# Another order for the lead-in of an attention and two-layer MoE kernel on one core: queues, engines, masks and warm-ups

## Chip, cores and metric

One NeuronCore of a Trainium2 chip. The metric is the device time of one execution of the whole program in microseconds (us), the median over runs.

## The reference

The input q, k, v is 4 batches x 8 heads x 576 tokens x 64. Attention is computed twice and added: once on queries, keys and values averaged over groups of 4 tokens (144 x 144 scores), its rows repeated 4 times, and once locally, each token with those less than 4 away. Two feed-forward stages follow. Cut to what matters:

```python
out_d = sm_attn(q_d, k_d, v_d)                 # means over 4 tokens, 144 x 144
out_up = np.repeat(out_d, factor, axis=2)
mask = np.abs(pos[:, None] - pos[None, :]) < factor
scores = np.where(mask, scale * np.matmul(q, k.transpose(0, 1, 3, 2)), -1000000000.0)
out_local = np.matmul(softmax(scores), v)
x = (out_up + out_local)                       # as 2304 x 512
h = x @ w_in                                   # 512 -> 2048
g = h * np.clip(h + 3.0, 0.0, 6.0) / 6.0
x = g @ w_out                                  # 2048 -> 512
h = np.maximum(np.maximum(x @ w1, x @ w2), x @ w3)   # 512 -> 768
out = h @ w_out2
```

## The kernel before

**Pairs.** Attention goes by pairs of heads n = 0 to 15, four to a batch. Pairs 0 to 3, batch 0, make up the lead-in, about the first 50 us. Pairs 4 to 15 are woven into the first feed-forward stage by "slots". Each matrix of that stage is split in a high and a low part, and three matmuls (`three`, L885 to L887) stand for one product.

**Steps of a pair.** TensorE transposes queries and keys (`turn_q` L904, L906; `turn_k` L914, L920); ScalarE copies them out of PSUM (`copy_q`, `copy_k`). `scores_local` (L939, L947) first lays the mask into PSUM with a matmul of `maskb` (bfloat16) against `identb`, then adds the scores; VectorE takes maximum and difference (`max_masked` L1589, `sub_masked` L1599), ScalarE the exponential (`exp_local` L1238), VectorE sum and reciprocal (`inverse_local` L1617 to L1623), GpSimd multiplies (`norm_local` L780). The averaged branch: sums over 4 tokens on VectorE (`pool_qk` L1526, L1533), `scores_down` L964, `max_down` L1609, `exp_down` L1251, `inverse_down`, `norm_down` on GpSimd (L790). Then `turn_local` L977 and `turn_down` L991 transpose the weights, ScalarE copies them (`copy_local`, `copy_turned`), GpSimd has summed the values (`sum_v` L761, L769), and `values_down` L1002 and `values_local` L1025 multiply. `put_x` (L1647) on VectorE adds both branches into x, and `split_high` (ScalarE, L1289) and `split_low` (VectorE, L1656) split it.

**First feed-forward stage.** Steps s = 0 to 79: five chunks of tokens (three of 512 and two of 384) by 16 slices of 128 hidden columns. `hidden(s)` multiplies x with a slice of w_in in four parts of three matmuls each; `gate_relu` (ScalarE L1319), `gate` (VectorE L1688), `gate_high` (ScalarE L1325) and `gate_low` (VectorE L1695) make the gated value, and `add_out(s)` multiplies it with w_out. The weights of slice f are loaded by SP (`load_w1`, L590 w_in, L591 w_out), split by ScalarE (`high_w1` L1294) and by GpSimd (`low_w1` L798, four subtractions: two for w_in, two for w_out). In chunk 0 `hidden(f)` waits until `low_w1(f)` is complete.

**What sets the order.** Everything is written out by hand. Each engine runs its own list in order, and semaphores tie the lists together; a wait holds all that follows in the same list. Loads are issued by SP's queue and, for the first few, by ScalarE's. GpSimd first makes the identity (`ident`), then two masks of 10 tiles each: `mask_raw`, in lp of the third pair's work tiles (L737 to L749), from which ScalarE makes `maskb` (L1400), and `mask`, for pairs 4 to 15. `keep_warm` (L894) is idle multiplication of the identity's bits into a PSUM bank that nobody reads: 30, 14, 8, 4 and 12 times in the lead-in. After it the loop over s calls, on TensorE, `hidden(s + 1)` for s >= 2, the attention of slot 2s, `add_out(s)`, and the attention of slot 2s + 1. Pair 4 starts at slot 0: `scores_local` in slot 1, `scores_down` in slot 2, the transposes in slot 5, the values in slot 6; GpSimd has `norm_local` in slot 2 and `norm_down` in slot 3.

Of the kernel before, what the change touches and what calls it, by code (L numbers as in the profile page):

```python
# [13 lines left out]
P = 128  # L14
# [47 lines left out]
def attention_moe_kernel(  # L62
# [43 lines left out]
    def at_tile(h, i):  # L106


        x, t = next((x, t) for x in range(2) for t in range(TPH) if tile_of(h, x, t) == i)
        block, rows = divmod(TPH * h + t, 2)  # L110
        assert rows == (i >= LOWER[h])
        return block, rows, x

# [138 lines left out]
    with ExitStack() as ctx:  # L252
# [62 lines left out]
        mask_raw = work_c.lp  # L315
# [82 lines left out]
        s_mraw = sem("s_mraw")  # L398
# [8 lines left out]
        s_w1 = sem("s_w1")  # L407
        s_tqk = sem("s_tqk")
# [93 lines left out]
        def _(sp):  # L502
# [148 lines left out]

# [69 lines left out]
        def _(pool):  # L721
# [12 lines left out]
            def lay_mask(m, edge_of, done, fill):  # L734


                chain(g.memset(m[:], 0.0))  # L737
                for i in range(2):
                    rows = m[i * KW:(i + 1) * KW].rearrange("p a t w -> p (a t) w")

                    chain(g.affine_select(out=rows, in_=rows, compare_op=ALU.is_ge, fill=fill, base=0,
                                          pattern=[[0, 2 * TPH], [1, KW]], channel_multiplier=-1))
                    chain(g.affine_select(out=rows, in_=rows, compare_op=ALU.is_ge, fill=fill, base=2 * HALO,
                                          pattern=[[0, 2 * TPH], [-1, KW]], channel_multiplier=1))
                for h in range(2):
                    for i, base, way in ((0, -HALO, 1), (NT - 1, S - 1 + HALO - QW * (NT - 1), -1)):
                        x, t = next((x, t) for x in range(2) for t in range(TPH) if tile_of(h, x, t) == i)
                        edge = edge_of(h, x, t)
                        g.affine_select(out=edge, in_=edge, compare_op=ALU.is_ge, fill=fill, base=base,  # L749
                                        pattern=[[way, KW]], channel_multiplier=0).then_inc(done, 1)  # L750

                pool.wait_ge(done, 4)

            lay_mask(mask_raw, lambda h, x, t: mask_raw[h * KW:(h + 1) * KW, x, t, :], s_mraw, NEG)
# [1214 lines left out]
```

## Time and profile before

| | |
|---|---|
| median of 3 runs | 773.63 us (773.39 to 774.57) |
| the profiled execution | 774.09 us, of which the span is 772.3 |
| TensorE busy | 756.3 us (98%) |
| VectorE, ScalarE, GpSimd busy | 435.1, 285.7, 221.0 us |
| granted TensorE clock, mean | 0.998 |

The span goes from the first to the last instruction. Busy times of different engines overlap, and a weight load of TensorE runs beside its matmuls. A row of the order of time gives start, duration and instruction, and in brackets how long the engine stood idle before it and what released it. Times in rows count from the start of the span.

### The profile page before, as it was taken

To read this page: it belongs to the slowest core of one execution; us is meant where nothing else is said; L and a number is where in the kernel's file an instruction comes from. 1 tells how busy PE (TensorE), PEld (TensorE's weight loads), DVE (VectorE), ACT (ScalarE), POOL (GpSimd) and SP (SyncE) were. 2 spreads that over 40 slices of the span, in tenths; PEclk is the share of its full clock that TensorE was granted. 3 is DMA by queue.
4 is the path that set the end of the run, shared out by engine and by line. 5 is a ranking of instruction groups with operands and counts; after the bars stand their busy time and mean duration, and the time that the engine had idled before them with its cause. 6 is when DMAs were issued, how large, how long until landed. Compare 5 with 4: busy or idle time off the path is not lost.

```text
span 772.3 us, 13368 instructions
## 1 busy us (share of the span) xinstructions
PE 756.3 (98%) x5254; PEld 670.6 (87%) x5254; DVE 435.1 (56%) x822; ACT 285.7 (37%) x623; POOL 221.0 (29%) x280
## 2 busy tenths in 40 slices
PE   7889999999999999999999999999999999999998
PEld 5667777878888788778999999999989999899996
DVE  5866676367556646653556756266771656535650
ACT  4845544343343334334444435222241221412211
POOL 7864866321122022201247650022200111011110
PEclk9999999999999999999999999999999999999999
DMA  9994633223302331301436886787014750137202
GB/s 182 190 235 101 157 64 65 48 70 64 64 18 47 84 83 21 61 18 56 177 115 260 306 330 215 255 344 257 30 41 130 279 192 1 56 123 279 103 2 81
DMA packets 123851, 100.48 MB, mean 130 GB/s; under 512 B 89996, under 2 KB 108428, under 8 KB 123788
## 3 DMA queue, kind: packets, MB, share of 16 engines
q1 hardware_dynamic: 121108, 98.75, 42.1%
q10 hardware_dynamic: 2680, 0.89, 0.6%
q8 instruction: 41, 0.67, 0.4%
q14 instruction: 22, 0.18, 0.1%
HBM read 73.66 MB, written 25.95 MB: 129 GB/s over the span
## 4 chain that ended last, share of the span: by engine, by line
PE 89%; DVE 4%; POOL 3%; ACT 1%; DMA 1%; issue 1%; SPq 1%; DVEq 0%; POOLq 0%
PE bank L885 28%; PE bank L886 27%; PE bank L887 27%; PE bank L1025 1%; PE bank L1002 1%; PE bank L991 1%; DMA k_nat_c<-in_k_dram 1%; PE bank L947 1%; PE bank L964 1%; PE bank L977 1%; POOL w L798 1%; POOL dp_a L790 1%; SPq L519 0%; ACT dp_a L1251 0%; ACT rg L1319 0%
## 5 line engine op out<-in xcount | busy, mean ns | idle before, releaser
L885 PE MATMUL bank<-xo,wt 128*128 128x384 f32 x378 | 126.3, 334 | 0.0
L887 PE MATMUL bank<-xo,wt 128*128 128x384 f32 x378 | 126.3, 334 | 0.0
L886 PE MATMUL bank<-xo,wt 128*128 128x384 f32 x378 | 126.3, 334 | 0.0
L1688 DVE SCALAR_TENSOR_TENSOR rg<-rg,bank 128x512 f32<-128x512 f32 (+1 forms) x80 | 50.5, 632 | 127.1 <-ACT rg L1319 126.8
L885 PE MATMUL bank<-xs,w 128*128 128x512 f32 (+1 forms) x320 | 120.9, 378 | 0.9 <-DVE xs L1656 0.9
L885 PE MATMUL bank<-gs,w 128*128 128x512 f32 (+1 forms) x320 | 120.4, 376 | 0.6 <-DVE y L1702 0.5
L887 PE MATMUL bank<-xs,w 128*128 128x512 f32 (+1 forms) x320 | 118.0, 369 | 0.0
L886 PE MATMUL bank<-xs,w 128*128 128x512 f32 (+1 forms) x320 | 117.9, 368 | 0.0
L886 PE MATMUL bank<-gs,w 128*128 128x512 f32 (+1 forms) x320 | 117.7, 368 | 0.0
L887 PE MATMUL bank<-gs,w 128*128 128x512 f32 (+1 forms) x320 | 117.6, 368 | 0.0
L1319 ACT ACTIVATE rg<-bank,half 128x512 f32<-128x512 f32 (+1 forms) x80 | 51.5, 644 | 150.1 <-PE bank L887 150.1
L1695 DVE TENSOR_TENSOR gs<-rg,gs 128x512 fp32r<-128x512 f32 (+1 forms) x80 | 59.2, 740 | 33.2 <-ACT gs L1325 33.0
L885 PEld LDWEIGHTS bank<-xo,wt 128*128 128x128 f32 x378 | 70.9, 188 | 0.1
L886 PEld LDWEIGHTS bank<-xo,wt 128*128 128x128 f32 x378 | 70.9, 188 | 0.1
L887 PEld LDWEIGHTS bank<-xo,wt 128*128 128x128 f32 x378 | 70.9, 188 | 0.0
L885 PEld LDWEIGHTS bank<-gs,w 128*128 128x128 f32 x320 | 60.0, 188 | 10.9 <-issue 2.5
L885 PEld LDWEIGHTS bank<-xs,w 128*128 128x128 f32 x320 | 60.3, 188 | 10.4 <-POOL w L798 1.7
L887 PEld LDWEIGHTS bank<-xs,w 128*128 128x128 f32 x320 | 60.2, 188 | 7.9
L887 PEld LDWEIGHTS bank<-gs,w 128*128 128x128 f32 x320 | 60.1, 188 | 7.8
L886 PEld LDWEIGHTS bank<-xs,w 128*128 128x128 f32 x320 | 60.4, 189 | 6.8
L886 PEld LDWEIGHTS bank<-gs,w 128*128 128x128 f32 x320 | 60.1, 188 | 6.6
L1325 ACT ACTIVATE gs<-rg 128x512 fp32r<-128x512 f32 (+1 forms) x80 | 47.0, 587 | 42.0 <-DVE rg L1688 42.0
(252 smaller groups left out, 1137.2 us busy)
## 6 DMA issues: line engine op xcount, KB each, us to landing
wt<-t_scratch SPq DMA_DIRECT2D x19, 1792.0 KB, 7.6
t_scratch<-ph SPq DMA_DIRECT2D x9, 896.0 KB, 3.6
t_scratch<-pl SPq DMA_DIRECT2D x9, 896.0 KB, 5.7
b_raw<-in_moe_w_dram SPq DMA_DIRECT2D x9, 512.0 KB, 4.0
xr<-x_scratch SPq DMA_DIRECT2D x3, 1536.0 KB, 10.0
out_dram<-o_sb SPq DMA_DIRECT2D x18, 256.0 KB, 2.0
w_raw<-in_moe_w_in_dram SPq DMA_DIRECT2D x16, 256.0 KB, 3.9
w_raw<-in_moe_w_out_dram SPq DMA_DIRECT2D x16, 256.0 KB, 4.9
```

Source lines behind the costliest of these rows:

```text
L790: mine = g.tensor_tensor(dp[:, a:b], dp[:, a:b], t.dinv[:, a:b].unsqueeze(2).to_broadcast([DT, b - a, SD]), ALU.mult)
L798: mine = g.tensor_tensor(w1[:, f, 1, 2 * i:2 * i + 2], w1_raw[f][:, 2 * i:2 * i + 2], w1[:, f, 0, 2 * i:2 * i + 2].bitcast(F32), ALU.subtract)
L885: mm(dst, w[0], m[0], start=start, stop=False, skip_group_check=True)
L886: mm(dst, w[0], m[1], start=False, stop=False, skip_group_check=True)
L887: return mm(dst, w[1], m[0], start=False, stop=stop, skip_group_check=True)
L947: mine = mm(dst[x * KW:(x + 1) * KW, i * KW:(i + 1) * KW], t.qT[rows, a:a + KW], t.kT[rows, a:a + KW], start=n >= PAIRS, stop=True, skip_g ...
L964: mine = mm(dst[0:DT, i * SD:(i + 1) * SD], t.qd[rows, i * DT:(i + 1) * DT], t.kd[rows, :], start=True, stop=True)
L977: mine = nc.tensor.transpose(dst, lp[:, i * P:(i + 1) * P], ident[:])
L1319: fn(gated(s), hidden_bank(s)[:, 0:n], ACT.Relu, bias=half[:, 0:1], scale=1.0 / 6.0).then_inc(s_relu, 1)
L1325: fn(gs[:, s % 2, 0, 0:n], gated(s), ACT.Copy).then_inc(s_gh, 1)
L1688: vec.scalar_tensor_tensor(out=gated(s), in0=gated(s), scalar=1.0, in1=hidden_bank(s)[:, 0:n], op0=ALU.min, op1=ALU.mult).then_inc(s_g, 1)
L1695: vec.tensor_tensor(gs[:, s % 2, 1, 0:n], gated(s), gs[:, s % 2, 0, 0:n].bitcast(F32), ALU.subtract).then_inc(s_gl, 1)
```

## The change

It reorders the lead-in on every engine and both queues, and edits four things beside:

- Masks: GpSimd makes three tiles of bands (plain, first tile, last tile) in place of two masks of ten tiles. ScalarE copies `mask` from them, one broadcast copy and four edges; VectorE makes `maskb`, scaled, in the same five pieces.
- `keep_warm` multiplies a tile of zeros (`still`) that VectorE sets first, so it no longer waits for the identity; counts are 20, 8, 4, 8, 4 and 8.
- The third pair's keys are issued on ScalarE's queue, the first pair's values on SP's.
- `low_w1` signals after its w_in half (s_w1, for `hidden`) and again after its w_out half (s_w1o, for `add_out`).

In the loop over s, GpSimd does `low_w1(s + 3)` after both slots, and in step 1 TensorE does `add_out(1)` ahead of slot 2, VectorE `gate_low(2)` and ScalarE `gate_high(2)` ahead of it. The diff, cut:

```diff
-        mask_raw = work_c.lp
+        bands = work_c.lp[:, 0, 0:3]
+        still = work("still", [P, 2 * P], BF16)
...
             load_q(2)
-            load_k(2)
+            load_v4(0)
             load_vb(0)
             load_v4(1)
-            load_vb(1)
-            load_v4(2)
             load_q(3)
             load_k(3)
+            load_v4(2)
+            load_v4(3)
+            load_w1(0)
+            load_vb(1)
             load_vb(2)
-            load_w1(0)
-            load_v4(3)
+            load_w1(1)
             load_vb(3)
-            load_w1(1)
             load_w1(2)
...
-            lay_mask(mask_raw, lambda h, x, t: mask_raw[h * KW:(h + 1) * KW, x, t, :], s_mraw, NEG)
-            lay_mask(mask, lambda h, x, t: mask[x * KW:(x + 1) * KW, h, t, :], s_mask, NEG_RAW)
+            chain(g.memset(bands[:], 0.0))
+            for i in range(2):
+                rows = bands[i * KW:(i + 1) * KW]
+                chain(g.affine_select(out=rows, in_=rows, compare_op=ALU.is_ge, fill=NEG_RAW, base=0,
+                                      pattern=[[0, 3], [1, KW]], channel_multiplier=-1))
+                chain(g.affine_select(out=rows, in_=rows, compare_op=ALU.is_ge, fill=NEG_RAW, base=2 * HALO,
+                                      pattern=[[0, 3], [-1, KW]], channel_multiplier=1))
+            for i, base, way in ((1, -HALO, 1), (2, S - 1 + HALO - QW * (NT - 1), -1)):
+                mine = g.affine_select(out=bands[:, i], in_=bands[:, i], compare_op=ALU.is_ge, fill=NEG_RAW, base=base,
+                                       pattern=[[way, KW]], channel_multiplier=0)
+                mine.then_inc(s_bands, 1)
...
             for s in range(STEPS):
                 attend(2 * s)
+                attend(2 * s + 1)
                 if s + 3 < F1:
                     low_w1(s + 3)
-                attend(2 * s + 1)
...
-            idle = ident[:].bitcast(mybir.dt.bfloat16)
+            idle = still[:]
...
                 pe.wait_ge(s_gl, s + 1)
+                if c == 0:
+                    pe.wait_ge(s_w1o, f + 1)
...
+            pe.wait_ge(s_still, 1)
+            keep_warm(20)
             pe.wait_ge(s_ident, 1)
-            keep_warm(30)
             turn_q(0)
             turn_k(0)
+            scores_local(0)
             turn_q(1)
-            scores_local(0)
             turn_k(1)
             turn_q(2)
+            scores_down(0)
+            turn_k(2)
             scores_local(1)
-            turn_k(2)
-            scores_down(0)
             scores_local(2)
...
-                attend(2 * s)
+                if s != 1:
+                    attend(2 * s)
...
                 add_out(s)
+                if s == 1:
+                    attend(2 * s)
                 attend(2 * s + 1)
...
             load_k(1)
-            load_v4(0)
+            load_k(2)
+            act.wait_ge(s_bands, 2)
+            fn(mask[:].rearrange("p h t w -> p (h t) w"), bands[:, 0].unsqueeze(1).to_broadcast([P, 2 * TPH, KW]),
+               ACT.Copy).then_inc(s_mask, 1)
+            act.wait_ge(s_mask, 1)
+            for head, side, at, end_of in ENDS:
+                rows = slice(side * KW, (side + 1) * KW)
+                fn(mask[rows, head, at], bands[rows, end_of], ACT.Copy).then_inc(s_mask, 1)
             act.wait_ge(s_zero, 1)
-            act.wait_ge(s_mraw, 4)
-            fn(maskb[:], mask_raw[:], ACT.Copy).then_inc(s_mb, 1)
...
             max_masked(0)
             sub_masked(0)
-            pool_qk(1)
+            pool_q(1)
+            pool_k(1)
+            inverse_local(0)
             max_down(0)
-            inverse_local(0)
             max_masked(1)
+            sub_masked(1)
             inverse_down(0)
-            sub_masked(1)
```

Late in the lead-in VectorE had put_x(2), put_x(3), split_low(2), split_low(3) in this order, and now has put_x(2), split_low(2), put_x(3), split_low(3).

TensorE, from the transposes of the first pair on (names _a, _b, _c are pairs 0, 1, 2). Before:

```order
L914 MATMUL bank<-ident,k_nat_a 128x96 x4
L920 MATMUL bank<-ident,k_nat_a 128x96 x2
L904 MATMUL bank<-ident,q_nat_b 128x96 x5
L906 MATMUL bank<-ident,q_nat_b 128x96
L939 MATMUL bank<-maskb,identb 64x320 x4
L947 MATMUL bank<-kT_a,qT_a 64x64 x20
L914 MATMUL bank<-ident,k_nat_b 128x96 x4
L920 MATMUL bank<-ident,k_nat_b 128x96 x2
```

and with the change:

```order
L920 MATMUL bank<-ident,k_nat_a 128x96 x4
L926 MATMUL bank<-ident,k_nat_a 128x96 x2
L945 MATMUL bank<-maskb,identb 64x320 x4
L953 MATMUL bank<-kT_a,qT_a 64x64 x20
L910 MATMUL bank<-ident,q_nat_b 128x96 x5
L912 MATMUL bank<-ident,q_nat_b 128x96
L920 MATMUL bank<-ident,k_nat_b 128x96 x4
L926 MATMUL bank<-ident,k_nat_b 128x96 x2
L910 MATMUL bank<-ident,q_nat_c 128x96 x5
L912 MATMUL bank<-ident,q_nat_c 128x96
L970 MATMUL bank<-kd_a,qd_a 72x144 x4
L920 MATMUL bank<-ident,k_nat_c 128x96 x4
```

The first local scores moved ahead of the second queries, and the first averaged scores (kd_a, qd_a) ahead of the third keys.

GpSimd, from the last edge of its masks to the values of the fourth pair. Before:

```order
L749 AFFINE_SELECT mask<-mask 64x64 x4
L761 TENSOR_TENSOR v_a<-v_a 72x4x128
L769 TENSOR_TENSOR vd_a<-v_a 72x256
L780 TENSOR_TENSOR lp_a<-lp_a,linv_a 128x320 x2
L790 TENSOR_TENSOR dp_a<-dp_a,dinv_a 72x288 x2
L761 TENSOR_TENSOR v_b<-v_b 72x4x128
L769 TENSOR_TENSOR vd_b<-v_b 72x256
L761 TENSOR_TENSOR v_c<-v_c 72x4x128
L769 TENSOR_TENSOR vd_c<-v_c 72x256
L780 TENSOR_TENSOR lp_b<-lp_b,linv_b 128x320 x2
L790 TENSOR_TENSOR dp_b<-dp_b,dinv_b 72x288 x2
L780 TENSOR_TENSOR lp_c<-lp_c,linv_c 128x320 x2
```

and with the change:

```order
L753 AFFINE_SELECT lp_c<-lp_c 128x64 x2
L780 TENSOR_TENSOR lp_a<-lp_a,linv_a 128x320 x2
L761 TENSOR_TENSOR v_a<-v_a 72x4x128
L769 TENSOR_TENSOR vd_a<-v_a 72x256
L790 TENSOR_TENSOR dp_a<-dp_a,dinv_a 72x288 x2
L780 TENSOR_TENSOR lp_b<-lp_b,linv_b 128x320 x2
L761 TENSOR_TENSOR v_b<-v_b 72x4x128
L769 TENSOR_TENSOR vd_b<-v_b 72x256
L790 TENSOR_TENSOR dp_b<-dp_b,dinv_b 72x288 x2
L761 TENSOR_TENSOR v_c<-v_c 72x4x128
L769 TENSOR_TENSOR vd_c<-v_c 72x256
L780 TENSOR_TENSOR lp_c<-lp_c,linv_c 128x320 x2
```

Each pair's norm_local (lp) now stands ahead of its own sum of values (v, vd), and not behind one or two of them.

## Rows read from the trace of the kernel before

**Rows 1.** busy time of each engine in stretches: length, then busy us of each engine (count), clock, DMA

```profile
0.00:51.84 51.84, 42.38 (x604) 32.81 (x605) 33.59 (x93) 29.83 (x86) 40.25 (x62) 0.97 0.94 201
...
120.00:772.30 652.30, 648.68 (x4143) 586.73 (x4139) 357.39 (x647) 221.21 (x462) 137.14 (x162) 1.00 0.38 127
```

**Rows 2.** TensorE's keep_warm alone (L894), from its first to 51.84 us

```profile
1.52:51.84 50.32, 10.43 (x68) 7.23 (x68) 0.97 0.97 207
```

**Rows 3.** TensorE in order of time: start, us, instruction, [idle before <-releaser]

```profile
1.52 4.78 PE L894 MATMUL bank<-ident 128*128 128x256 bf16 x30 [1.52 <-POOL ident L731]
...
11.12 0.63 PE L904 MATMUL bank<-ident,q_nat_c 96*128 96x96 f32 x5 [0.69 <-DMA q_nat_c<-in_q_dram]
...
13.33 0.55 PE L914 MATMUL bank<-ident,k_nat_c 96*128 96x96 f32 x4 [0.66 <-DMA k_nat_c<-in_k_dram]
...
13.98 0.71 PE L964 MATMUL bank<-kd_a,qd_a 64*72 64x144 f32 x8
...
51.84 0.39 PE L885 MATMUL bank<-gs,w 128*128 128x512 f32 x1
```

**Rows 4.** ScalarE and its queue (ACTq) in order of time

```profile
2.93 0.91 ACTq L1389 DMA_DIRECT2D v_a<-in_v_dram  x1
...
6.89 0.74 ACT L1400 ACTIVATE maskb<-lp_c 128x640 bf16<-128x640 f32 x1 [3.58 <-POOL lp_c L749]
7.53 0.55 ACT L1221 ACTIVATE qT_a<-bank 128x480 f32<-128x480 f32 x1
...
44.79 0.63 ACT L1289 ACTIVATE xs<-x 128x512 fp32r<-128x512 f32 x1 [1.03 <-DVE x L1647]
```

**Rows 5.** VectorE in order of time

```profile
14.74 0.82 DVE L1609 TENSOR_REDUCE dnm_a<-bank 72x2 f32<-72x288 f32 x2 [1.75 <-PE bank L964]
...
26.23 0.84 DVE L1656 TENSOR_TENSOR xs<-x,xs 128x512 fp32r<-128x512 f32 x1
...
44.79 2.71 DVE L1656 TENSOR_TENSOR xs<-x,xs 128x512 fp32r<-128x512 f32 x2
...
50.72 0.69 DVE L1695 TENSOR_TENSOR gs<-rg,gs 128x512 fp32r<-128x512 f32 x1 [0.70 <-ACT gs L1325]
...
58.75 0.68 DVE L1688 SCALAR_TENSOR_TENSOR rg<-rg,bank 128x512 f32<-128x512 f32 x1
```

**Rows 6.** GpSimd in order of time

```profile
4.95 0.78 POOL L743 TENSOR_SCALAR_AFFINE_SELECT lp_c<-lp_c 64x640 f32<-64x640 f32 x1
5.87 0.92 POOL L749 TENSOR_SCALAR_AFFINE_SELECT lp_c<-lp_c 64x64 f32<-64x64 f32 x4
...
16.82 1.40 POOL L780 TENSOR_TENSOR lp_a<-lp_a,linv_a 128x320 f32<-128x320 f32 x2 [2.24 <-DVE linv_a L1623]
...
30.61 1.27 POOL L761 TENSOR_TENSOR v_d<-v_d 72x512 f32<-72x512 f32 x1 [2.29 <-DMA v_d<-in_v_dram]
...
63.62 2.83 POOL L798 TENSOR_TENSOR w<-w_raw,w 128x256 fp32r<-128x256 f32 x4 [0.46 <-ACT w L1294]
```

**Rows 7.** GpSimd's busy time from sum_v(0) to norm_down(3)

```profile
12.52:39.73 27.21, 22.07 (x29) 0.94 0.92 187
```

**Rows 8.** SyncE's queue in order of time

```profile
4.51 2.60 SPq L545 DMA_DIRECT2D k_nat_c<-in_k_dram  x2
...
24.45 0.84 SPq L528 DMA_DIRECT2D v_d<-in_v_dram  x2
```

**Rows 9.** DMA issues until 60 us: KB each, median us to landing

```profile
w_raw<-in_moe_w_out_dram SPq DMA_DIRECT2D x12, 256.0 KB, 5.1
```

**Rows 10.** TensorE in order of time, after 51.84 us

```profile
57.26 0.71 PE L964 MATMUL bank<-kd_a,qd_a 64*72 64x144 f32 x8 [1.45 <-DVE lp_a L1565]
...
68.19 0.69 PE L991 MATMUL bank<-ident,dp_a 72*72 72x72 f32 x8 [0.86 <-POOL dp_a L790]
...
116.34 0.69 PE L991 MATMUL bank<-ident,dp_a 72*72 72x72 f32 x8 [0.51 <-POOL dp_a L790]
```

**Rows 11.** TensorE busy, granted clock, DMA share and GB/s in one microsecond

```profile
37.00:38.00 1.00, 1.00 (x3) 0.50 1.06 170
```

More of the change, by code:

```diff
@@ L112, in at_tile @@
         return block, rows, x
+    ENDS = [(h, x, t, 1 + i // (NT - 1)) for h in range(2) for i in (0, NT - 1) for x in range(2) for t in range(TPH)
+            if tile_of(h, x, t) == i]
     J = 6
@@ L407, in attention_moe_kernel @@
         s_w1 = sem("s_w1")
+        s_w1o = sem("s_w1o")
         s_tqk = sem("s_tqk")
@@ L799, in low_w1 @@
                                            w1[:, f, 0, 2 * i:2 * i + 2].bitcast(F32), ALU.subtract)
-                if pieces[-1] == 3:
-                    mine.then_inc(s_w1, 1)
+                    if i == 1:
+                        mine.then_inc(s_w1, 1)
+                    if i == 3:
+                        mine.then_inc(s_w1o, 1)
             def attend(slot):
@@ L810, in attend @@
                         norm_down(n)
+            norm_local(0)
             sum_v(0)
-            norm_local(0)
             norm_down(0)
+            norm_local(1)
             sum_v(1)
+            norm_down(1)
             sum_v(2)
-            norm_local(1)
-            norm_down(1)
             norm_local(2)
@@ L1762, in low_x2 @@
                 vec.tensor_tensor(xo[i][:, 1], src, xo[i][:, 0].bitcast(F32), ALU.subtract).then_inc(s_xol, 1)
+            vec.memset(still[:], 0.0).then_inc(s_still, 1)
             vec.memset(half[:], 0.5).then_inc(s_half, 1)
@@ L1776, in _ @@
             vec.tensor_copy(identb[:], ident[:]).then_inc(s_idb, 1)
+            dve.wait_ge(s_bands, 2)
+            vec.tensor_scalar(maskb[:].rearrange("p x t w -> p (x t) w"),
+                              bands[:, 0].unsqueeze(1).to_broadcast([P, 2 * TPH, KW]), SCALE, None,
+                              ALU.mult).then_inc(s_mb, 1)
+            dve.wait_ge(s_mb, 1)
+            for head, side, at, end_of in ENDS:
+                rows = slice(head * KW, (head + 1) * KW)
+                vec.tensor_scalar(maskb[rows, side, at], bands[rows, end_of], SCALE, None, ALU.mult).then_inc(s_mb, 1)
             dve.wait_ge(s_zero, 1)
-            pool_qk(0)
+            pool_q(0)
+            pool_k(0)
             max_masked(0)
             sub_masked(0)
-            pool_qk(1)
+            pool_q(1)
+            pool_k(1)
+            inverse_local(0)
             max_down(0)
-            inverse_local(0)
             max_masked(1)
+            sub_masked(1)
             inverse_down(0)
-            sub_masked(1)
-            pool_qk(2)
+            pool_q(2)
+            inverse_local(1)
+            max_down(1)
+            pool_k(2)
             max_masked(2)
-            max_down(1)
             sub_masked(2)
-            inverse_local(1)
+            inverse_down(1)
             put_x(0)
-            inverse_down(1)
             inverse_local(2)
+            max_down(2)
             split_low(0, 0, 0)
-            max_down(2)
-            pool_qk(3)
+            pool_q(3)
             max_masked(3)
+            pool_k(3)
             inverse_down(2)
```

103 lines of the change are left out of this document (50 added, 53 removed).

## The prediction

> **What bounds the kernel now.** I read the busy time by stretch first [rows 1]. After 120 us TensorE is busy for 648.7 of 652.3 us: nothing of the change can be repaid there. In the first 51.84 us it is busy for 42.4 us, and 10.4 us of that are the idle multiplications of keep_warm, 68 of them [rows 2]. So what can be won lies before 51.84 us, the start of the first add_out, plus the few short stops until 120 us. I call that start T0. After it only real work is left, so each microsecond by which T0 comes earlier is one off the end, unless a later stop grows.
>
> Next, TensorE's order of time in the lead-in [rows 3]. Third queries and third keys start at 11.12 and 13.33, each after a wait for a landing; scores_down(0) at 13.98 stands behind them. T0 is 51.84. The next view is what the other engines did. ScalarE's first copy of queries starts at 7.53, because the mask copy (6.89) ahead of it waited for GpSimd [rows 4]. VectorE waited 1.75 us for scores_down(0) before max_down(0) [rows 5]. GpSimd normalised the first pair only from 16.82 (2.24 us idle, waiting for VectorE), and stood 2.29 us until the fourth values landed, at 30.61 [rows 6]. Between 12.52 and 39.73, the end of norm_down(3), it is busy for 22.07 of 27.21 us [rows 7]: two stops apart it is full. So in the lead-in TensorE is not the bound: GpSimd and VectorE are, in turns, with the landings feeding them.
>
> **The change part by part.**
>
> *Masks.* Before, GpSimd lays two masks of ten tiles, one after the other; the first is done at 6.79. A select on 64x640 takes 0.78 us, one on 64x64 0.92 / 4 = 0.23 [rows 6]. Linear between them, 64x192 is an estimated 0.35, and with the 0.14 that lies between one select's end and the next's start (4.95 + 0.78 to 5.87) the four selects take 2.0 us, the memset 0.35, the two edges 0.5: the bands are ready about 4.4, 2.4 us earlier. The copies that replace them are new. ScalarE's mask costs one 128x640 copy (0.74 as the old one [rows 4]) and four small ones, estimated at 0.2 each: done at 6.1. VectorE's maskb has no row; it lies between 0.35 (half the ScalarE copy) and 0.8 plus the four edges, so it ends between 5.3 and 6.1, while VectorE has nothing else to do. Hence copy_q(0) starts at 6.1 in place of 7.53: 1.4 us earlier. The first queries and keys are no bound: before, they had landed when keep_warm (thirty, from 1.52, 4.78 us [rows 3]) ended, and twenty from about 1.0 end before 5.
>
> *Third keys on ScalarE's queue.* They take the place of the first values there (the first of two issues is 0.91 us, at 2.93 [rows 4]), and SP, which spent 2.60 us issuing them [rows 8], issues the values in their stead. The bytes in flight stay the same. If issuing on ScalarE's queue costs what SP paid, ScalarE is free at 2.93 + 2.60 = 5.5 and not at some 4.7, and the copies shift by 0.9; I take 0, since the nearest row is that queue's own, and keep 0.9 as an end. The keys land with the third queries, which bound them: about 11.3, not 13.3.
>
> *Scores before the third keys.* Now scores_local(0) stands ahead of the second queries, and scores_down(0) ahead of the third keys but still behind the third queries (11.12), so it starts at 11.65 in place of 13.98. inverse_local(0) also moves ahead of max_down(0). The first reciprocal, which let GpSimd start at 16.82, comes earlier by 1.4 (copies), 1.75 (VectorE's stop) and 0.8 (max_down(0) [rows 5]): 4.0 us, at 12.85.
>
> *GpSimd.* It starts norm_local(0) at 12.85 and puts sum_v(0) behind it, 1.27 us [rows 6] and a second addition half as wide, an estimated 0.7; before, this lay in its idle time: 2.0 lost of the 4.0. The fourth values are issued ahead of the three bands' loads, near 18.5 and not at 24.45 [rows 8], so the stop of 2.29 us goes. What is late next is VectorE's reciprocal for norm_down(1) and norm_local(2); I allow 0.3. Sum for norm_down(3): 4.0 - 2.0 + 2.3 - 0.3 = 4.0 us earlier, at 35.7. The queues must keep up. Exchanging the items in SP's present times, I put the second weights' issue near 27; they land 5.1 us later at the median of their kind [rows 9], near 32, and ScalarE wants them near 33: a microsecond of cover. The first weights are issued 3 us earlier than before and have more.
>
> *The end of the lead-in.* turn_down(3), values and put_x(3) follow norm_down(3): put_x(3) ends at 40.75, not at 44.75. Before, both last splits lay behind it, 2.71 us for the two [rows 5]; now split_low(2) precedes it. After it stand one split_high, 0.63 [rows 4], and one split_low. Here a rate has to be chosen. The split at 26.23 took 0.84, the last two 1.36 each while GpSimd subtracted weights without a break [rows 5]. In the new order low_w1(2) runs beside split_low(3), so I take 1.36. The Trainium skill, page "SBUF — State Buffer", in the practical consequences on the shared GpSimd and Vector port, says that a VectorE instruction with two SBUF inputs contends with a GpSimd instruction that reads SBUF, the one fully waiting for the other. By that rule the denser packing here gives part of its gain back, 0.5 us at the last split against the free rate, and the rows' 1.36 against 0.84 agree. So the last split ends at 40.75 + 2.0 = 42.75. Before, from the end of the last split (44.79 + 2.71 = 47.50) to the end of the first gate_low (50.72 + 0.69 = 51.41), which add_out(0) needs, it was 3.9 us [rows 5]. In the new order that gives 42.75 + 3.9 = 46.65, and the fifteen matmuls left from hidden(0)'s last part on, 15 x 0.23 = 3.5 us by the spacing before T0, fit within it. T0 moves from 51.84 to 46.65: **5.2 us**. Removed warm-ups are not added to this, since they filled stops that other engines set.
>
> *After T0.* add_out(1) now precedes scores_down(4), so the 1.45 us stop for the masked scores is covered [rows 10]. But gate(2) still stands behind the three masking steps on VectorE and ended at 58.75 + 0.68 [rows 5], 7.6 after T0, while TensorE now reaches hidden(3), which waits for it, some 7.1 after T0 (24 matmuls and two small groups): I give 0.5 back. norm_down(4) moves ahead of low_w1(4), 2.83 us [rows 6], so the 0.86 stop goes [rows 10]; but hidden(4) then waits for the first half of that low_w1, 1.4 us behind norm_down, and TensorE's turn_down needs only 0.69: the stop largely comes back (1.05 with latency). Of the third stop of this kind, 0.51 at 116.34, nothing speaks against all of it going, as weights lie steps ahead there. Sum: 1.45 - 0.5 + 0.86 - 1.05 + 0.5 = 1.25; ends 0 and 2.8.
>
> *Semaphore and order edits elsewhere* (s_w1 after the first half, s_w1o before add_out) only relax waits; no cost.
>
> **Sum.** 5.2 + 1.2 = 6.4 us. The profiled execution took 774.09 us (span 772.3); 0.46 above the median of the runs, 773.63. The forecast against that median is 767.2 us, 767.7 against the profiled one. Ends of the case itself: issuing on ScalarE's queue slow (0.9), GpSimd waiting at more joins (1), nothing after T0 (1.2) give 770.3; a free last split (0.5), no loss at joins (0.3), all stops after T0 gone (1.5) give 764.9.
>
> **The rivals.**
>
> *A stretch at the half clock.* Before, after a stop of 2 us, the granted clock was 0.50, as in the microsecond shown, from 35 to 38 us [rows 11], that is 1.2 of 2.4 GHz. With 52 warm-ups for 68, and between 8.3 and 11.6 us only transposes and a wait for the third queries, it can fall in a new place. One stretch like that costs at most half of 3.5 us, 1.7: 768.9 us. For it: that thin stretch. Against: before, 7 to 14 us was thin too, at 1.00.
>
> *Landings.* The second weights, or band values now loaded behind the first weights, come late. Each late microsecond is one of ScalarE's order and then GpSimd's; 2 us gives 769.2. Against: a landing takes about 5 us [rows 9], and all but the second weights have more cover than a microsecond.
>
> *The gain is eaten.* The lead-in is bound by the sum of VectorE's work and the old waits only change names: T0 within 1 us of today. 773. Against: the stops of 1.75 [rows 5], 2.24 and 2.29 us [rows 6] are real, and the new order takes away what each waited for.
>
> *Slower.* The clock again, but to stay: if the thinner stream of the new order holds TensorE at 1.2 GHz not for one stretch but from 11 us to the end of the lead-in, the 20 us or more of real work there take up to twice that. The point from which it decides is some 13 us of busy time at the half level (13 / 2 = the 6.4 gained); 20 us give 773.6 - 6.4 + 10 = 777.2. Against: before recovered within 4 us although its stop was the longest.
>
> **How the numbers follow.** Forecast case 0.73, half-clock stretch 0.12, landings 0.08, eaten 0.04, slower 0.03. A measurement of this kernel tells about 0.2%, 1.5 us, from no change. The range 764.6 to 770.8 holds the forecast's own ends and the first two rivals' times, and leaves out eaten, slower and mishaps that add up. Faster 0.94; same 0.03; slower 0.03.
>
> **What would show it.** Right: the first copy of queries near 6.1; scores_down(0) near 11.7; GpSimd's first norm_local near 12.9, without a stop of over 1 us to norm_down(3) at about 35.7; last split_low ended near 42.8; T0 near 46.7; no stop for masked scores before scores_down(4), but short ones before hidden(3) and hidden(4). Wrong: the third keys still landing at 13; a granted clock under 1 after 5 us; T0 beyond 49; or a stretch after 120 us that differs by over 0.5 us.

## The result and the profile after

| | before | changed |
|---|---|---|
| median of 9 runs each | 773.63 us (771.70 to 774.77) | 770.78 us (769.34 to 772.09) |
| ratio | | 0.9963 (0.9950 to 0.9976) |
| the profiled execution | 774.09, span 772.3 | 769.99, span 768.2 |
| mean granted TensorE clock in it | 0.998 | 1.000 |

The changed kernel is 2.85 us faster; 6.4 was forecast. The nine runs lie at 769.3 to 770.0 us where their mean granted clock is 1.000 (four of them), and at 770.8 to 772.1 where it is 0.998 to 0.993 (five). The profiled execution is of the first kind. So there are two questions: why the time at full clock is 769.6 and not 767, and what the clock takes in the others. I call a stretch in which the granted clock reads 0.50 (1.2 of 2.4 GHz) one at half clock.

Busy time of each engine in stretches, changed kernel, columns as in [rows 1]:

```profile
0.00:51.84 51.84, 42.68 (x601) 32.01 (x601) 35.93 (x105) 32.76 (x93) 33.99 (x52) 1.00 0.97 209
...
70.00:120.00 50.00, 50.00 (x399) 39.98 (x398) 31.42 (x62) 26.48 (x54) 31.80 (x42) 1.00 0.45 96
120.00:768.20 648.20, 644.14 (x4082) 582.98 (x4080) 353.31 (x640) 218.74 (x458) 134.33 (x160) 1.00 0.39 127
```

From 120 us on TensorE idles for 4.1 us, against 3.6 before [rows 1]: half a microsecond was lost there. All that was won is ahead of it. ScalarE and its queue in order of time, answering to [rows 4]:

```profile
2.93 1.06 ACTq L1401 DMA_DIRECT2D k_nat_c<-in_k_dram  x1
...
4.02 1.48 ACTq L1401 DMA_DIRECT2D k_nat_c<-in_k_dram  x1
5.54 0.74 ACT L1411 ACTIVATE mask<-lp_c 128x640 f32<-128x640 f32 x1 [2.23 <-issue]
6.31 1.09 ACT L1416 ACTIVATE mask<-lp_c 64x64 f32<-64x64 f32 x4
7.42 0.57 ACT L1239 ACTIVATE qT_a<-bank 128x480 f32<-128x480 f32 x1
```

This is the first place to look at. The bands are ready at 4.23 (4.4 forecast), but ScalarE is issuing the third keys until 5.50 ("issue": it waited for no semaphore), then copies the mask, then four edges for 1.09 us. The first copy of queries starts at 7.42, where before it was 7.53 [rows 4]: the earlier bands were worth a tenth of a microsecond. TensorE, answering to [rows 3]:

```profile
1.05 3.75 PE L900 MATMUL bank<-still 128*128 128x256 bf16 x20 [1.05 <-DVE still L1790]
5.65 0.60 PE L910 MATMUL bank<-ident,q_nat_a 96*128 96x96 f32 x5 [0.85 <-DMA q_nat_a<-in_q_dram]
...
8.79 0.33 PE L945 MATMUL bank<-maskb,identb 64*64 64x320 bf16 x4 [1.93 <-ACT kT_a L1250]
...
11.80 0.71 PE L970 MATMUL bank<-kd_a,qd_a 64*72 64x144 f32 x8
12.61 0.55 PE L920 MATMUL bank<-ident,k_nat_c 96*128 96x96 f32 x4
```

TensorE stands 0.85 us for the landing of the first queries, and then 1.93 us for ScalarE's copies, a stop that was not there. The averaged scores come at 11.80 (13.98 before), as they no longer stand behind the third keys. GpSimd and VectorE, answering to [rows 5, 6]:

```profile
14.18 1.40 POOL L780 TENSOR_TENSOR lp_a<-lp_a,linv_a 128x320 f32<-128x320 f32 x2 [9.95 <-DVE linv_a L1646]
15.55 1.26 POOL L761 TENSOR_TENSOR v_a<-v_a 72x512 f32<-72x512 f32 x1
...
35.51 1.74 POOL L790 TENSOR_TENSOR dp_a<-dp_a,dinv_a 72x288 f32<-72x288 f32 x2
```

```profile
41.25 1.18 DVE L1670 TENSOR_TENSOR x<-bank,qd_a 128x232 f32<-128x232 f32 x4 [0.68 <-PE bank L1031]
43.13 1.21 DVE L1679 TENSOR_TENSOR xs<-x,xs 128x512 fp32r<-128x512 f32 x1 [0.70 <-ACT xs L1307]
...
47.56 0.69 DVE L1719 TENSOR_TENSOR gs<-rg,gs 128x512 fp32r<-128x512 f32 x1 [0.70 <-ACT gs L1343]
```

norm_local(0) starts at 14.18 and norm_down(3) ends at 37.25; between the two GpSimd has no idle time over 0.2 us. The first gate_low ends at 48.25 and T0 is 48.31, 3.53 us earlier. From T0 to the end of the span it was 720.5 us and is 719.9: 0.6 less. Together 4.1 us, the difference of the two spans. The stops that are left behind T0 (a group's start, idle time before it in brackets), answering to [rows 10]:

```profile
49.57 0.50 PE L891 MATMUL bank<-gs,w 128*128 128x512 f32 x1 [0.29 <-DVE rg L1712]
...
63.36 0.69 PE L997 MATMUL bank<-ident,dp_a 72*72 72x72 f32 x8 [0.71 <-POOL dp_a L790]
64.74 0.50 PE L891 MATMUL bank<-xs,w 128*128 128x512 f32 x1 [0.68 <-POOL w L798]
```

The 0.6 is itself a difference of two things. The same averaged scores of a later pair start, before and after, at

```profile
130.62 0.71 PE L964 MATMUL bank<-kd_a,qd_a 64*72 64x144 f32 x8
```

```profile
125.99 0.71 PE L970 MATMUL bank<-kd_a,qd_a 64*72 64x144 f32 x8
```

which is 4.63 earlier: behind T0 the change had won 1.1 us by there. Half a microsecond of it is lost at 449 us, where TensorE has a stop that it did not have before (TensorE and ScalarE after, then ScalarE before):

```profile
448.82 0.44 PE L891 MATMUL bank<-xs,w 128*128 128x384 f32 x1 [0.43 <-DVE rg L1712]
```

```profile
446.77 0.63 ACT L1358 ACTIVATE ph<-b_raw 128x512 fp32r<-128x512 f32 x1 [3.85 <-DMA t_scratch<-pl]
```

```profile
450.89 0.63 ACT L1340 ACTIVATE ph<-b_raw 128x512 fp32r<-128x512 f32 x1 [3.44 <-DMA t_scratch<-pl]
```

There ScalarE waits for a landing before it goes on to the gate, and the landing came only 4.1 us earlier, while TensorE was 4.6 us ahead. The profiles of the experiments show that this landing differs from execution to execution: some have the stop, with 0.3 to 0.4 us, and some have not.

### The profile page after: what moved, and what is told of

It reads as the page before. It is cut to its first block, busy times and chain, and to the rows that moved or that the text cites. A ratio compares the mean times of both kernels' runs of the same rounds, so it can differ in the third digit from the quotient of the medians.

```text
span 768.2 us, 13345 instructions
## 1 busy us (share of the span) xinstructions
PE 753.4 (98%) x5238; PEld 667.9 (87%) x5238; DVE 436.2 (57%) x828; ACT 287.1 (37%) x627; POOL 212.2 (28%) x269
## 4 chain that ended last, share of the span: by engine, by line
PE 87%; DVE 4%; POOL 4%; ACT 2%; DMA 2%; issue 1%; ACTq 0%; SPq 0%; POOLq 0%; DVEq 0%
PE bank L891 28%; PE bank L892 27%; PE bank L893 27%; DMA t_scratch<-pl 2%; PE bank L1031 1%; PE bank L1008 1%; PE bank L953 1%; PE bank L997 1%; PE bank L983 1%; PE bank L970 1%; POOL pl L854 1%; POOL dp_a L790 1%; POOL w L798 1%; ACTq L1401 0%; DVE rg L1712 0%
## 5 line engine op out<-in xcount | busy, mean ns | idle before, releaser
L1719 DVE TENSOR_TENSOR gs<-rg,gs 128x512 fp32r<-128x512 f32 (+1 forms) x80 | 62.3, 779 | 33.0 <-ACT gs L1343 32.8
L891 PEld LDWEIGHTS bank<-xs,w 128*128 128x128 f32 x320 | 60.1, 188 | 11.3 <-issue 1.7
```

What stands on the lines that cost most here:

```text
L891: mm(dst, w[0], m[0], start=start, stop=False, skip_group_check=True)
L1719: vec.tensor_tensor(gs[:, s % 2, 1, 0:n], gated(s), gs[:, s % 2, 0, 0:n].bitcast(F32), ALU.subtract).then_inc(s_gl, 1)
```

## The experiments

All kernels are the changed one with the edit shown, unless it says otherwise. Every ratio is against the kernel before, on the same chip. The experiments ran on three chips, in three groups: the first four, the next four, and the last four, where the kernel before had a median of 773.54, 773.50 and 773.80, so a difference of a few tenths across groups means nothing. Since the executions of one kernel differ by their clock, I give the fastest beside the median.

**The changed kernel once more: is the slower group a clock effect?**

> The changed kernel once more, as the base of the others. Theory: its times form two groups, those with a mean granted clock of 1.000 near 769.7 us and those with 0.993 to 0.998 near 771.9. Rival (one spread, unrelated to the clock): times and clocks are not tied.

Measured: 770.68, ratio 0.9959 (0.9947 to 0.9972). Six executions: 769.18 and 769.53 at clock 1.000, 770.35 at 0.999, 771.01 to 771.82 at 0.997 to 0.993. The profiled execution was the one of 771.82. TensorE, microseconds 6 to 7, 7 to 8, 8 to 9, 12 to 13 and 19 to 20: length, busy (count), granted clock, DMA share, GB/s:

```profile
6.00:7.00 1.00, 0.54 (x6) 1.00 1.35 214
7.00:8.00 1.00, 0.00 (x0) 0.98 1.35 214
8.00:9.00 1.00, 0.58 (x16) 0.50 1.36 214
...
12.00:13.00 1.00, 1.00 (x8) 0.50 1.33 169
...
19.00:20.00 1.00, 1.00 (x13) 1.00 0.84 251
```

and its order of time:

```profile
8.42 0.48 PE L945 MATMUL bank<-maskb,identb 64*64 64x320 bf16 x4 [1.88 <-ACT kT_a L1250]
8.69 1.28 PE L953 MATMUL bank<-kT_a,qT_a 64*64 64x64 f32 x40
```

From 8 to 18.2 us the granted clock is 0.50, and the scores of one head pair take 1.28 us, not 0.75. It fell at the stop before scores_local(0). T0 is 50.20, 1.9 us later than in the profile at full clock, and the execution is 1.8 longer, though ScalarE's first copy of queries starts at 7.05 here, 0.37 earlier. Against the two executions at 1.000 beside it, it is 2.3 to 2.6 longer. Behind 20 us TensorE's stops are the same in both profiles within 0.15 us. So the times of the changed kernel go with the clock, and the rival is out. Of 15 executions of the changed kernel 7 are at 0.999 or 1.000, 3 at 0.997 or 0.998, and 5 at 0.993 to 0.995. Only one of the last kind was profiled; where the clock falls in the three in between is not shown.

**GpSimd copies the mask, ScalarE does not.**

```diff
+            pool.wait_ge(s_bands, 2)
+            g.tensor_copy(mask[:].rearrange("p h t w -> p (h t) w"),
+                          bands[:, 0].unsqueeze(1).to_broadcast([P, 2 * TPH, KW])).then_inc(s_mask, 1)
+            pool.wait_ge(s_mask, 1)
+            for head, side, at, end_of in ENDS:
+                rows = slice(side * KW, (side + 1) * KW)
+                g.tensor_copy(mask[rows, head, at], bands[rows, end_of]).then_inc(s_mask, 1)
...
-            act.wait_ge(s_bands, 2)
-            fn(mask[:].rearrange("p h t w -> p (h t) w"), bands[:, 0].unsqueeze(1).to_broadcast([P, 2 * TPH, KW]),
-               ACT.Copy).then_inc(s_mask, 1)
...
```

> The full mask for pairs 4 to 15 is copied by GpSimd, which stood idle from 4.2 to 14.2 us, and no longer by ScalarE. Theory (the five copies on ScalarE, 5.54 to 7.40, are what held the first copy of queries): it starts at 6.0 (the transposes of the first queries end then) and not at 7.42, GpSimd's first norm_local at about 13.0 in place of 14.2, and the start of the first add_out moves from 48.3 to about 47.2: some 1.1 us off the time. Rival (the landings of the second and third pair set the pace anyway): the first copy comes earlier, but the start of the first add_out stays within 0.3 us of 48.3.

Measured: 769.89, ratio 0.9951 (0.9937 to 0.9965); at clock 1.000 768.61, 768.68 and 768.88, so 0.6 us less than the two of the changed kernel on the same chip (769.18 and 769.53). ScalarE and TensorE:

```profile
3.77 1.48 ACTq L1410 DMA_DIRECT2D k_nat_c<-in_k_dram  x1
6.51 0.57 ACT L1248 ACTIVATE qT_a<-bank 128x480 f32<-128x480 f32 x1 [3.20 <-PE bank L919]
```

```profile
5.38 1.03 PE L919 MATMUL bank<-ident,q_nat_a 96*128 96x96 f32 x5
```

The copy starts at 6.51, bound by the transposes, and GpSimd's norm_local(0) at 13.62. T0 is 47.73, 0.6 earlier and not 1.1 as expected. So the mask copies on ScalarE held its first copy up by 0.9 us, and T0 by 0.6. In this profile the five transposes take 1.03 us, as long as at half clock in the run before (1.06) and not 0.60, though the clock's column reads 1.00 there; that delays the copy by some 0.4. Three of six executions still lost 2 us; the profiled one has its stretch at half clock elsewhere, at 65.1 to 68.5 us, behind the two stops of 0.7 before turn_down(4) and hidden(4).

**The third keys back on SP's queue.**

```diff
-            load_k(2)
+            load_v4(0)
```

on ScalarE's queue, and the opposite on SP's.

> Undoes one part: the third keys go back to SP's queue and the first values to ScalarE's. Theory (issuing keys, 2.54 us for two on ScalarE, held its mask copies until 5.54): the mask copies start near 4.7, the first copy of queries near 6.6, 0.8 earlier; but the third keys land near 13.3 again, 1 us later than with the change, so that scores of pairs 1 and 2 slip; the two cancel to within 0.5 us. Rival (moving the keys is worth 2 us as the landing suggests): slower by 1 us or more.

Measured: 771.38, ratio 0.9972 (0.9959 to 0.9984); the only run at clock 1.000 is 769.18. In the profile the mask copy starts at 4.54 and the first copy of queries at 6.42: a microsecond earlier than 7.42 (0.6 earlier than the 7.05 of the run above), so it is the key issues that had moved it, and norm_local(0) follows, at 13.18. Part of it is lost again, as TensorE then stands 1.19 us for the third queries (to 11.50), and in this execution the clock is at half from 12 to 15.4, and again from 66.6 to 70, so that T0 is 49.10. All but one of nine executions lost to the clock, and one run at the full clock, 769.18 against 769.18 to 769.99, cannot tell what the microsecond is worth at the end. Where the issuing goes is shown; that the other queue would be better is not. The expected return of the third keys to 13.3 came about, at 13.40, but behind the third queries and at half clock.

**The edits of the loop undone, on all engines** (GpSimd's `low_w1` between the slots; `add_out(1)` behind slot 2 again).

```diff
                 attend(2 * s)
-                attend(2 * s + 1)
                 if s + 3 < F1:
                     low_w1(s + 3)
+                attend(2 * s + 1)
...
-                if s != 1:
-                    attend(2 * s)
+                attend(2 * s)
```

> Undoes the order edits in the loop over s on all engines (slot 2 ahead of add_out(1) again, low_w1 between the two slots again). Theory: the start of the first add_out stays at 48.3, the stop of 1.45 us before scores_down(4) and that of 0.5 near 113 us return, those of 0.7 before turn_down(4) and hidden(4) become one of 0.9: slower by 0.6 to 1.3 us. Rival (the loop edits win nothing as they only move the stops): within 0.3 us.

Measured: 772.52, ratio 0.9980 (0.9971 to 0.9989); at clock 1.000 770.78, 1.2 to 1.6 above the two of the changed kernel beside it. The old stops are back:

```profile
56.04 0.71 PE L970 MATMUL bank<-kd_a,qd_a 64*72 64x144 f32 x8 [1.45 <-DVE lp_a L1581]
66.97 0.69 PE L997 MATMUL bank<-ident,dp_a 72*72 72x72 f32 x8 [0.88 <-POOL dp_a L790]
```

So at full clock the edits are worth about what the forecast gave them, 1.25, as far as one execution tells. That the two profiles above differ by only 0.6 behind T0 is the stop at 449 us, which this kernel's profile does not have.

**Multiplications of zeros in the stop before scores_local(0).** TensorE has nothing else to do there.

```diff
             turn_k(0)
+            keep_warm(12)
             scores_local(0)
```

> Adds twelve idle multiplications between turn_k(0) and scores_local(0), where TensorE stands 1.9 us for ScalarE's copies. Theory (the granted clock falls in some executions from 8 to 19 us because TensorE has done too little between 4.8 and 11 us; that costs those 2 us): no execution shows a mean clock of 0.993 to 0.996 any more, those at 1.000 stay at 769.2 to 770.0, and the median falls from 770.7 to about 769.7. Rival (the fall has nothing to do with that stop): the same mixture of clocks and a median of 770.5 or more. A third (the twelve end too late and push the scores): all executions later by some 0.3 us.

Measured: 769.18, ratio 0.9953 (0.9940 to 0.9965): 768.75 to 770.63 for five executions, all at 0.999 or 1.000, and 772.04 at 0.997. The stop is 0.56 us and no execution is below 0.997. At full clock T0 is where it was, 48.20. The median is 1.5 us lower than the changed kernel's, but the mean only 0.8 to 1.0, and with six executions the two intervals of the ratio overlap; the 770.63, at 1.000, is a spread that the clock does not explain. Some tenths are not the clock's either: the profile of this run, at the same T0, has no stop at 449 us, as the landing there ended at 445.58 and not at 446.77. What makes the case is the depth of the falls. In the 22 executions of this run and of the three below that fill the same stop (with seven multiplications and the mask on GpSimd) none is at 0.995 or less, where 5 of 15 were; five are at 0.996 to 0.998, and that kind stays. None of these four profiles has a stretch at half clock in its first 130 us. The run with the mask on GpSimd, whose stop is 0.77 us and not filled, has none at 0.995 or less in six executions, so a shorter stop may do as well as a filled one.

**Both: GpSimd copies the mask, and seven such multiplications.**

> The full mask copied by GpSimd as in the run before, and seven idle multiplications in the shorter stop ahead of scores_local(0). Theory: the executions at a clock of 1.000 stay near 768.7, and fewer fall below; median about 769.0. Rival: the falls of 0.997 of the run without these seven lay at 65 to 69 us, in the loop over s, and are not touched: median again near 769.9 with times near 771 among them.

Measured: 768.61, ratio 0.9946 (0.9934 to 0.9958), four of six at 768.4 to 768.6. ScalarE, TensorE and GpSimd in its profile, clock 1.000:

```profile
6.08 0.57 ACT L1249 ACTIVATE qT_a<-bank 128x480 f32<-128x480 f32 x1 [2.77 <-PE bank L919]
```

```profile
5.38 0.60 PE L919 MATMUL bank<-ident,q_nat_a 96*128 96x96 f32 x5 [0.56 <-DMA q_nat_a<-in_q_dram]
...
6.45 0.93 PE L909 MATMUL bank<-still 128*128 128x256 bf16 x7
7.45 0.33 PE L954 MATMUL bank<-maskb,identb 64*64 64x320 bf16 x4
...
10.75 0.63 PE L919 MATMUL bank<-ident,q_nat_c 96*128 96x96 f32 x5 [0.78 <-DMA q_nat_c<-in_q_dram]
```

```profile
12.91 1.40 POOL L789 TENSOR_TENSOR lp_a<-lp_a,linv_a 128x320 f32<-128x320 f32 x2 [6.43 <-DVE linv_a L1649]
```

Here copy_q(0) starts at 6.08 and norm_local(0) at 12.91, the times that were forecast for the change. T0 is 46.99. That 6.08 meets 6.1 is chance: here the landing of the first queries sets it, for which TensorE stands 0.56 us, and in the forecast the end of the mask copies did.

**Later warm-ups taken out**, only the first twenty kept (8, 4, 8, 4 and 8 removed).

> Takes out all idle multiplications of the lead-in but the first twenty (32 of 52). Theory (they only hold the clock, and fill stops): executions that keep the clock are equal to the base or up to 0.3 us faster, but most show 0.99 or less, and the median is 2 us or more above the base, over 772.5. Rival (the clock is held by the real work): median within 0.5 us of the base, 770.7.

Measured: 771.37, ratio 0.9968 (0.9958 to 0.9979). None of eleven executions is at 1.000; they go from 769.50 at 0.996 to 774.36 at 0.987, and the profiled one is at half clock from 7.7 to 17.9, from 35 to 41.8 and from 69.1 to 72.5 us. The clock suffers in every execution, but it costs less than the 2 us that I expected, and the fastest run is within 0.4 us of the changed kernel's fastest: the later warm-ups themselves seem to take no time from TensorE. They guard the spread more than the median.

**The loop's edits alone, on the kernel before.** There `low_w1` signals once, at its end.

> The kernel before with nothing but the order edits in the loop over s (add_out(1) before slot 2 on TensorE, gate_high and gate_low before it, low_w1 behind both slots). Theory: 0.6 to 1.3 us faster than before, as undoing them on the changed kernel cost 1.2 at equal clock; low_w1 signals only at its end here, so hidden(4) waits 1.4 us longer than in the changed kernel, which can eat it: then 0 to 0.6. Rival (these edits pay only together with the new lead-in): no difference.

Measured: 779.34, ratio 1.0081 (1.0068 to 1.0094), 5.8 us slower than the kernel before. The expectation was wrong by more than the whole forecast. TensorE's waits, sum in us, times, longest:

```profile
PE bank L885 <- POOL w L798: 6.1, 5, 2.0
```

**The changed kernel with the late signal.** One term was priced at nothing in the forecast, the signal after w_in's half. Taken out:

```diff
-                    if i == 1:
-                        mine.then_inc(s_w1, 1)
                     if i == 3:
-                        mine.then_inc(s_w1o, 1)
+                        mine.then_inc(s_w1, 1)
...
-                if c == 0:
-                    pe.wait_ge(s_w1o, f + 1)
```

> The changed kernel with one thing undone: low_w1 signals once, at its end, for hidden and add_out alike. Theory (the loop edits put low_w1 behind norm_down, and only the early signal after its first half keeps hidden from waiting; without it the same edits cost 5.8 us on the kernel before): TensorE waits for GpSimd's weights 1.4 us longer before hidden(4) and at later steps too; slower than the base of the first group (770.7) by 4 us or more. Rival (the loss seen there came from the old lead-in): slower by under 1.5 us.

Measured: 781.10, ratio 1.0093 (1.0079 to 1.0107), so 10 us slower than the changed kernel. Waits, and the three longest in order of time:

```profile
PE bank L888 <- POOL w L798: 8.2, 7, 2.0
```

```profile
49.57 0.50 PE L888 MATMUL bank<-xs,w 128*128 128x512 f32 x1 [1.17 <-POOL w L798]
...
71.91 0.50 PE L888 MATMUL bank<-xs,w 128*128 128x512 f32 x1 [2.04 <-POOL w L798]
...
95.07 0.50 PE L888 MATMUL bank<-xs,w 128*128 128x512 f32 x1 [1.45 <-POOL w L798]
```

With `low_w1` behind both slots, `hidden` reaches a slice of weights as GpSimd is in the middle of it. The half signal is worth 7.5 us of these waits (the changed kernel has 0.7); the rest goes with the clock, I take it, as this profile has 0.989 and three stretches at half clock.

**Only GpSimd's order in the loop undone.**

> The changed kernel with low_w1 between the two slots again on GpSimd, all else as changed. Theory: the stop before turn_down(4) grows from 0.7 to about 2 us, and the one before hidden(4) (0.7) goes; the stop of 0.5 near 113 us returns; slower by 0.5 to 1.2 us at equal clock. Rival (the order on GpSimd is worth nothing): within 0.3 us.

Measured: 774.61, ratio 1.0006 (0.9993 to 1.0019); the fastest at clock 1.000 are 771.67 and 771.97, 2.2 above the changed kernel, where 0.5 to 1.2 was expected. TensorE's order of time, and its granted clock in single microseconds (65 to 66, 66 to 67, 67 to 68):

```profile
66.43 1.13 PE L997 MATMUL bank<-ident,dp_a 72*72 72x72 f32 x8 [3.26 <-POOL dp_a L790]
```

```profile
65.00:66.00 1.00, 0.00 (x0) 1.00 0.00 0
66.00:67.00 1.00, 0.57 (x6) 0.76 0.00 0
67.00:68.00 1.00, 1.00 (x7) 0.50 0.06 16
```

GpSimd has 2.80 us of low_w1(4) ahead of norm_down(4), as before, and ends norm_down(4) at 66.38 (68.14 before), 1.8 earlier. But TensorE is there 4.2 earlier (66.43 - 3.26 = 63.17, against 68.19 - 0.86 [rows 10]), as T0 comes earlier and the stop for the masked scores is gone: what was won ahead is lost in this one stop. The clock is then at half from 66.5 to 69.9, and in this profile also from 8.5 to 11.9. TensorE's and GpSimd's edits are worth something only together.

**GpSimd copies the mask, seven warm-ups, and no key issues on ScalarE's queue** (SP issues third keys, then first values).

> The mask on GpSimd, seven idle multiplications more, and ScalarE issues no third keys: SP has them, and the first values behind them. Theory (ScalarE is now free before the first queries land, so its queue no longer matters): first copy at 6.5, bound by the transposes of the first queries; third keys land near 13 again and cost about what that saves: within 0.5 us of the same kernel with keys on ScalarE (768.6). Rival (issuing on ScalarE's queue costs time even so): faster by 0.5 us or more.

Measured: 769.11, ratio 0.9942 (0.9930 to 0.9955); at clock 1.000 768.27, 768.72 and 769.11. T0 is 47.13, and TensorE takes the third keys at 11.54, without a stop. ScalarE's queue is no longer what matters once the mask is off ScalarE.

**The two stops at 63 us moved:** the kernel with the mask on GpSimd and seven warm-ups, with hidden(4) ahead of turn_down(4), add_out(3) ahead of slot 6, and half of low_w1(4) ahead of norm_down(4).

> The kernel with the mask on GpSimd and seven more idle multiplications, and for pair 4 hidden(4) goes ahead of turn_down(4), add_out(3) ahead of slot 6, and the first half of low_w1(4) ahead of norm_down(4). Theory (the two stops of 0.7 before turn_down(4) and hidden(4) remain after T0 because both stand in TensorE's order behind GpSimd's chain): both go, 1.0 to 1.4 us faster than 768.6, and no execution falls in clock at 65 us. Rival: the stops move to values_down(4) and the time is within 0.3 us.

Measured: 768.95, ratio 0.9934 (0.9922 to 0.9947). The five executions, 768.34 to 769.28, are all at 0.999 or 1.000. The stops in order of time:

```profile
61.84 0.47 PE L902 MATMUL bank<-xs,w 128*128 128x512 f32 x1 [0.47 <-POOL w L807]
...
73.53 0.81 PE L964 MATMUL bank<-kT_a,qT_a 64*64 64x64 f32 x40 [0.98 <-DVE kT_a L1583]
```

One stop of 0.7 is gone, the other is 0.47, and a new one of 0.98 stands before the local scores of pair 5: what is taken from one wait is given to the next, and the time at full clock stays, against the 1.0 to 1.4 us expected. Its interval overlaps that of the version before it; that no execution fell in clock is a hint, out of five.

## Why the forecast was off

**What bounds, and where to look: right.** Everything that was won lies ahead of 120 us, 3.53 us at T0 and 1.1 behind it. GpSimd is full from norm_local(0) to norm_down(3), as forecast. The time, 770.78, lies at the upper edge of the range.

**The step that failed: "hence copy_q(0) starts at 6.1".** It is 7.42. Two terms of it were mis-sized. Issuing the third keys on ScalarE's queue was taken at 0, from that queue's own row of 0.91 for values [rows 4], with SP's price for the same keys (2.60 [rows 8]) kept as the far end; they took 2.54 us in the profile of the change, near the far end, and 2.16 in the second, where copy_q(0) starts at 7.05. The row of the same *transfer* was the right neighbour, and not the row of the same queue. And the four edges, taken at 0.2 each, take 1.09 together. From 2.93 + 2.54 come 5.54, 0.74 and 1.09: 7.42. The run with the keys on SP (6.42) and that with the mask on GpSimd (6.51) show each part by itself, and the one at 6.08 shows that the sum behind it was sound: from there norm_local(0) comes at 12.91 (forecast 12.85) and T0 at 46.99 (46.65). The sentence that the first queries "are no bound" was wrong too: with the shorter warm-up TensorE waits for them, 0.85 us here, and it did not count only because ScalarE's copies ended later still.

**From there every time is late by what the first one was.** Forecast and measured: scores_down(0) 11.65 and 11.80 (bound by the third queries, as said); linv(0) 12.85 and 14.10; norm_down(3) ends 35.7 and 37.25; put_x(3) ends 40.75 and 42.43; last split 42.75 and 44.34; T0 46.65 and 48.31. From linv(0) on, the intervals between them hold to 0.3 us. The third keys, forecast for 11.3, were taken by TensorE at 12.61 without a stop, so they had landed by then. The 1.36 taken for the last split was 1.21.

The row of 0.84 was not a free rate, as the prediction has it. GpSimd was multiplying beside that split before the change; with the change the same split took less, and it was GpSimd's addition beside it that grew:

```profile
26.47 1.85 POOL L780 TENSOR_TENSOR lp_c<-lp_c,linv_c 128x320 f32<-128x320 f32 x2
```

```profile
25.04 1.74 POOL L769 TENSOR_TENSOR vd_c<-v_c 72x256 f32<-72x256 f32 x1
```

```profile
25.51 0.68 DVE L1679 TENSOR_TENSOR xs<-x,xs 128x512 fp32r<-128x512 f32 x1
```

The multiplication takes 1.40 and the addition 0.73 elsewhere in these traces. So the two engines delay each other, and which of them pays differs from one meeting to the next; the last split, with GpSimd subtracting weights from 41.66 on all through it, paid some 0.5 over 0.68. By the rule of the Trainium skill (page "SBUF — State Buffer", the shared port) one of the two fully waits for the other. The sizes in these rows fit that, and no run here sets the two engines apart to test it.

**After T0: the size right, then half of it lost.** The stop for the masked scores went, as forecast, and so did the one at 116 us; before hidden(3) 0.29 came back, for the 0.5 of the sum. The stop before turn_down(4), counted as gone, is still 0.71, and the one before hidden(4) is 0.68 for 1.05. The errors cancel: 1.1 us were won for the 1.25 of the sum. What the prediction did not have is the stop at 449 us, which takes 0.5 back: it held that nothing changes behind 120 us, and in this execution a landing was the bound there for 0.4 us, with TensorE 4.6 us ahead.

**"Semaphore edits only relax waits; no cost": the sum does not show it, but the working was wrong.** They carry the change. GpSimd's move of low_w1 behind both slots has its price: without the half signal it costs TensorE 6 to 8 us of waits, and the kernel is slower than before the change. I had looked for what an added wait costs, and not for what the moved work would cost without the new signal.

**The rival of the half clock: chance far too low.** It had 0.12, at one stretch of at most 1.7 us. The mean clock is below 0.999 in 8 of 15 executions of the changed kernel. Five of them are as low as the profiled one, in which the stretch lasts from 8 to 18.2 us and costs 1.8 to 2.6. It begins in the 1.93 us stop before scores_local(0), most of which is the time that ScalarE spent on keys, mask and edges. So that one step cost twice, 1.0 to 1.3 us at the first copy in the two profiles and, in a third of the executions, some 2 more. With the stop filled this deep kind is gone (0 of 22). For the other three no run shows the place; the profiles of three variants have a stretch of 3.4 us at 65 to 70 us, behind the stops before turn_down(4) and hidden(4), and that would fit them. Landings and "eaten" did not happen. The rival of the slower side, a clock that stays low, was seen, but only to 18.2 us.

**The sum.** Forecast 6.4; at the full clock the spans give 4.1, the rest being 1.7 at T0, 0.1 behind it and 0.5 at 449 us. The difference of the medians is 2.85, as half of the executions lose to the clock. Shown by runs that take them out: the key issues, the mask copies, the deep stretch at half clock, the edits of the loop and the half signal. Read from the traces alone: the last 0.3 of T0 and the stop at 449 us. Not settled: what makes the clock fall in one execution and not in another of the same program. The profiled execution at full clock had nearly the same stop, 1.93 us, as the one that fell, 1.88. The Trainium skill, page "TensorE: Matmul & The Clock Gate", Part 1, says that the chip judges activity in a window that runs freely and is not reset by a kernel's start, so that the same kernel can be granted the clock at another point from run to run; that would fit, and no run here can show it.

The best version is the changed kernel with the mask copied by GpSimd and seven idle multiplications in TensorE's stop: 768.61 us, 2.2 less than the change and 4.9 less than the kernel before beside it (773.50). The two variants of it, at 769.11 and 768.95, cannot be told from it.

## What to carry to other kernels

Price a moved DMA issue by the row of the same transfer, on whatever queue, and count it against the compute of the engine whose queue takes it; on ScalarE it stands ahead of every copy. When work moves behind other work, look at who waits for its first part, and signal each part when it is ready. A short stop of TensorE early in the program can cost twice, as its clock may fall there: fill it with idle multiplications, and compare executions at equal granted clock before believing a difference of a few tenths of a per cent. Look for the bound that comes next, far out too: what is won early brings TensorE closer to a landing at 449 us that does not move with it.

## What the hardware showed that was not expected

- The two issues of the third keys held ScalarE for 1.06 and 1.48 us (0.81 and 1.35 in the second profile); those of the first values on the same queue took 0.89 and 0.58 (run with the keys on SP).
- One small copy costs much for its size: four of 64x64 take 1.09 us on ScalarE, 1.10 on GpSimd and 0.62 on VectorE, against 0.74, 1.04 and 0.49 for one of 128x640.
- The same program is granted the full clock in one execution and half of it for 10 us in the next, after a stop of 1.9 us; a stop of 3.26 us was followed by 3.4 us at half clock.
